# Masked heads of a fused attention and MLP kernel: the layout of the value products, the homes of the turned probabilities, and who scales the output

## The chip, the cores and the metric

The kernel runs on one core of a Trainium2 chip. The metric is the device time of a whole execution in microseconds; shown are runs of the kernel before, with median, lowest and highest, and the profile of one execution.

## What is computed

Three models in a row: bucketed ("hashed") attention over 16 heads, an MLP with token mixing, and four causal experts with gates. Only the first is touched:

```python
# q, k, v: (2, 8, 768, 64); proj: (64, 6)
q_bits = (einsum('bhsd,dk->bhsk', q, proj) > 0); k_bits likewise
mask = bucket(q_bits)[..., :, None] == bucket(k_bits)[..., None, :]
scores = where(mask, q @ k.T / 8, -1e9)
attn = exp(scores - max(scores)); attn = attn / (sum(attn) + 1e-9)
x = attn @ v              # heads side by side: (2, 768, 512)
x = mlp(mix(x)); out = experts(x)
```

## The kernel before, in words

Engines are TensorE (PE), VectorE (DVE), ScalarE (ACT), GpSimd (POOL) and SyncE (SP, which issues the DMAs). The order of work on each is written out by hand; they meet only at semaphores. `hashed_attention` runs the 16 heads through `run_heads`: two heads, a loop over i = 1 to 6 with two heads a turn, then the rest. Each engine has a `head(h, p)`, one stage (p = h % 2); a stage holds the scores of head h, the end of head h-1, and preparation of head h+1.

One head has 768 queries and keys, in six tiles of 128 queries. `scores` (L345, L346) makes tile j, 128 x 768, in one of two slots of psS; `score_slot` picks it so that the hash fits into the same rotation. The masks come as extra rows of the score product: `hash_both` (L318) multiplies q and k by the projection into a score slot (`hash_slot`), `make_bits` (L546, DVE) turns signs into rows of bits, and SP spreads these by four DMAs (L279). DVE takes the row maximum from the slot (`row_max`, L519) and in `scale_and_bias` makes a scale (0 or 1, L528) and a bias (L529); ACT's `exp` (L441) reads the slot and writes one of three probs tiles. PE transposes the tile in six pieces (`transposes`, L359) into the two banks of psT; ACT turns the first bank into pt (L450), DVE the second (L536). pt is one tile of 128 x 6 x 768 for all heads.

`value_products(h, p, c)` (L376) multiplies v by the query half c of pt. v has 64 columns, so it fills half of PE's columns: key tiles alternate between the column halves, even ones on partitions 0 to 63 of psO bank c, odd ones on 64 to 127. So each bank holds two partial sums. `copy_output` (ACT, L457) brings bank c to o_t, `fold` (L387) transposes it back into the bank by three 128 x 128 pieces, `add_halves` (DVE, L563) adds the two partial sums into o_sum, and POOL's `normalise` (L671) multiplies by the reciprocal of the row sums into X. All of that is done twice a head, c = 0 and 1.

PE's order of a stage, which the others' orders follow:

```python
scores(h, p, 0); transposes(h - 1, 1 - p, 4); hash_both(h + 1, 1 - p); value_products(h - 1, 1 - p, 0)
scores(h, p, 1); transposes(h - 1, 1 - p, 5); early_mix(h)
scores(h, p, 2); fold(h - 1, 1 - p, 0); transposes(h, p, 0)
scores(h, p, 3); value_products(h - 1, 1 - p, 1); early_sum(h); transposes(h, p, 1)
scores(h, p, 4); transposes(h, p, 2); scores(h, p, 5); transposes(h, p, 3); fold(h - 1, 1 - p, 1)
```

A score tile waits until exp has read its slot; so does the hash. Besides the turns, ACT rounds q (`round_q`, `copy_q`), POOL scales q, rounds k and splits both. SP's `next_loads` loads q and k of head h+2 (L244), places the bits of head h+1, and loads v (L247) once the value products of two heads ago are done. Behind the last head's loads SP issues the mixer's inputs and the MLP's weights (`load_mlp_weights`, L1758 to L1766): w1 and w2 come in four chunks of four of the 16 tiles. After the heads, `mix_tokens` mixes the tokens of both batches (the first already in the last stage, `early_mix`), and `channel_mlp` starts.

Of the kernel before, what the change touches and what calls it, by code (L numbers as in the profile page):

```python
# [14 lines left out]
F32 = mybir.dt.float32  # L15
# [118 lines left out]
def hashed_attention(nc, mix, mlp, heads_home, load_mixer, load_mlp_weights, mixer_in, u_s, v_rep, v_hhll, g_hlhl, part, qk_2, v_n, proj_2, con, psS, psT, psO, X):  # L134
# [13 lines left out]
    with ExitStack() as ctx:  # L148
# [8 lines left out]
        with nc.sbuf_tensor("pt", [P, QT, S], F32) as pt:  # L157
# [4 lines left out]
        o_t = sb("o_t", [P, S])  # L162
        o_sum = sb("o_sum", [P, QT, D])
        negmax = sb("negmax", [P, 2, QT])
# [35 lines left out]
        sum_done = sem("sum_done")  # L200
# [14 lines left out]

        def score_slot(p, j):

            return (7 * p + j + (j > 0)) % 2

        def hash_slot(p):  # L220

            return (7 * (1 - p) + 1) % 2
# [40 lines left out]
        mix_tensor, mix_scalar, mix_vector, mix_gpsimd, u_split = mix(ctx, norm_done, sum_done, v_split, g_split)  # L263
        mlp_preset, mlp_sync, mlp_tensor, mlp_scalar, mlp_vector, mlp_gpsimd = mlp(ctx, mlp_home, u_split)
        build_constants(nc, ctx, con, start_loads)
        with nc.Block() as block:
            @block.sync
            def _(sp):
# [36 lines left out]
                load_mlp_weights(sp)  # L305
# [3 lines left out]
            def _(pe):  # L309
                def hash_both(h, p):  # L310

                    if not exists(h):
                        return
                    wait_q(pe, h, p)
                    if low_bound(h, 2):
                        pe.wait_ge(exp_done, 6 * (h - 1))
                    for c in range(2):
                        last = nc.tensor.matmul(psS[c * D:(c + 1) * D, hash_slot(p), 0, 0:HALF], pj[:],  # L318
                                                raw[p][:, c * HALF:(c + 1) * HALF], start=True, stop=True)
                    last.then_inc(hashed, 1)  # L320

                def scores(h, p, j):
                    if not exists(h):
                        return
                    slot = score_slot(p, j)
                    if j == 0:
# [3 lines left out]
                        if low_bound(h, 1):  # L330
                            pe.wait_ge(k_split, h)
                            pe.wait_ge(exp_done, 6 * h - 1)
# [30 lines left out]
                def value_products(h, p, c):  # L363
# [9 lines left out]
                    q = slice(c * HALF, (c + 1) * HALF)  # L373
# [6 lines left out]
                def fold(h, p, c):  # L380
# [3 lines left out]
                    pe.wait_ge(o_ready, 2 * h + c + 1)  # L384
                    for n in range(TH):
                        j = TH * c + n
                        last = nc.tensor.transpose(psO[:, c, n * P:(n + 1) * P], o_t[:, j * P:(j + 1) * P], con["ident"][:])  # L387
                    last.then_inc(fold_done, 1)

                def early_mix(h):  # L390

                    if last_stage(h):
                        pe.wait_ge(mixer_in, 5 * 16)
                        pe.wait_ge(norm_done, 2 * NH)
# [15 lines left out]
                def head(h, p):  # L410
# [3 lines left out]
                    value_products(h - 1, 1 - p, 0)  # L414
# [21 lines left out]
            def _(act):  # L436
                def exp(h, p, j):
                    if not exists(h):
                        return
                    act.wait_ge(bias_ready, 6 * h + j + 1)  # L440
                    nc.scalar.activation(probs[j % 3][:].rearrange("p (c n) -> p c n", c=2),  # L441
                                         psS[:, score_slot(p, j), :, 0:HALF],
# [3 lines left out]
                def turn(h, p, j):  # L446
# [3 lines left out]
                    nc.scalar.activation(pt[:, 0:TH, j * P:(j + 1) * P], psT[:, 0, 0:HALF].rearrange("p (t q) -> p t q", q=P),  # L450
                                         ACT.Copy).then_inc(turned[0], 1)

                def copy_output(h, p, c):
                    if not exists(h):
                        return
                    act.wait_ge(pv_done, 2 * h + c + 1)
                    nc.scalar.activation(o_t[:, c * HALF:(c + 1) * HALF], psO[:, c, 0:HALF],  # L457
                                         ACT.Copy).then_inc(o_ready, 1)
# [24 lines left out]
                def head(h, p):  # L483
                    turn(h - 1, 1 - p, 4)
                    exp(h, p, 0)
                    round_q(h + 1, 1 - p)
                    copy_output(h - 1, 1 - p, 0)
# [6 lines left out]
                    exp(h, p, 1)  # L494
                    turn(h, p, 0)
                    exp(h, p, 2)
# [3 lines left out]
                    copy_output(h - 1, 1 - p, 1)  # L500
# [4 lines left out]
                    exp(h, p, 4)  # L505
# [8 lines left out]
            def _(dve):  # L514
                def row_max(h, p, j):
# [3 lines left out]
                    nc.vector.tensor_reduce(negmax[:, p, j:j + 1], psS[:, score_slot(p, j), :, 0:HALF], AXIS.XY,  # L519
# [1337 lines left out]
```

## Time and profile before

| | |
|---|---|
| median of 3 runs | 695.64 us (694.75 to 696.90) |
| span of the profiled execution | 693.2 us, from its first to its last instruction |
| PE, DVE, ACT, POOL busy, share of the span | 96%, 52%, 57%, 42% |
| mean granted clock of PE | 0.997 of full speed |
| bytes read and written in HBM | 26.75 and 3.15 MB |

The record gives the profiled execution's span; the time that the runs report has what lies around the span as well, and its median is 2.4 us above it. In a timeline each line has the start, the duration, the engine, the line of the kernel, the operation, the tiles (out<-in), shapes and the number of instructions; a bracket gives idle time of the engine before it and what ended it. A duration begins with the instruction's data fetch and overlaps its neighbours'; what a group costs the engine is read from start to start.

### The profile page before, as it was taken

The page shows a single profiled execution, that of the slowest core. Times are in us where ns is not written, and L with a number is a line of the kernel's source. Part 1 is how long each engine was busy: PE and PEld are TensorE (multiplying, and loading weights), DVE is VectorE, ACT ScalarE, POOL GpSimd, SP SyncE. Part 2 cuts the span into 40 slices and gives each one's busy share as a digit, 9 for nine tenths or more (in the row PEclk, how much of TensorE's full clock was granted, in tenths as well). Part 3 has the DMA queues.
Part 4 walks back from the last instruction along what each step waited for, and adds up shares of the span by engine and source line. Part 5 has one row for each costly group of instructions (what it writes and reads, how often), then busy time and mean ns, then how long its engine had stood idle before and what let it go on. Part 6 is the DMA issues. An engine that isn't in the chain of part 4 may idle for free. (4 is left out here: it accounts for less than half of the span.)

```text
span 693.2 us, 11887 instructions
## 1 busy us (share of the span) xinstructions
PE 666.4 (96%) x3770; PEld 530.7 (77%) x3770; DVE 363.1 (52%) x839; ACT 395.2 (57%) x802; POOL 291.3 (42%) x257
## 2 busy tenths in 40 slices
PE   6899999999999999999999999999999999999987
PEld 4677667677767658888888888888888978888866
DVE  5787878878787857111141111411113778886582
ACT  5777777777777767333353333433334667676574
POOL 7345454454545013644456444565454012332120
PEclk9999999999999999999999999999999999999999
DMA  4122112123210595000000000000000000000102
GB/s 163 53 90 89 63 62 64 61 70 100 71 61 19 142 337 142 1 0 0 0 0 0 0 0 0 0 0 0 0 0 9 23 1 1 1 1 30 62 2 92
DMA packets 26924, 31.36 MB, mean 45 GB/s; under 512 B 9664, under 2 KB 20880, under 8 KB 26896
## 3 DMA queue, kind: packets, MB, share of 16 engines
q1 hardware_dynamic: 26896, 31.01, 14.3%
q8 instruction: 15, 0.25, 0.1%
q14 instruction: 13, 0.11, 0.0%
HBM read 26.75 MB, written 3.15 MB: 43 GB/s over the span
## 5 line engine op out<-in xcount | busy, mean ns | idle before, releaser
L924 DVE SCALAR_TENSOR_TENSOR hid_l<-psT,hid_h 128x512 fp32r<-128x512 f32 x48 | 33.2, 691 | 207.0 <-ACT hid_h L904 207.0
L441 ACT ACTIVATE probs<-psS,scale_bias 128x768 f32<-128x768 f32 x96 | 95.2, 992 | 31.8 <-DVE scale_bias L529 31.4
L519 DVE TENSOR_REDUCE negmax<-psS 128x1 f32<-128x768 f32 x96 | 91.6, 954 | 30.1 <-PE psS L346 27.6
L955 POOL TENSOR_TENSOR w_l<-w_raw,w_h 128x512 fp32r<-128x512 f32 x48 | 61.7, 1284 | 95.6 <-ACT w_h L893 95.6
L359 PE MATMUL psT<-ident,probs 128*128 128x128 f32 x576 | 84.2, 278 | 3.7 <-ACT pt L450 1.8
L359 PEld LDWEIGHTS psT<-ident,probs 128*128 128x128 f32 x576 | 67.2, 141 | 20.5 <-issue 9.6
L904 ACT ACTIVATE hid_h<-psT 128x512 fp32r<-128x512 f32 x48 | 28.8, 600 | 93.7 <-PE psT L854 93.7
L345 PE MATMUL psS<-k_hh,q_lh 128*128 128x384 f32 x192 | 74.5, 388 | 4.9 <-ACT probs L441 1.7
L960 POOL TENSOR_TENSOR w_l<-w_raw,w_h 128x512 fp32r<-128x512 f32 x48 | 61.9, 1290 | 34.1 <-ACT w_h L897 34.1
L854 PE MATMUL psT<-x_h,w_h 128*128 x192 | 74.8, 390 | 0.1
L854 PE MATMUL psT<-x_h,w_l 128*128 x192 | 74.7, 389 | 0.0
L868 PE MATMUL psS<-hid_h,w_h 128*128 128x512 f32 x192 | 74.7, 389 | 0.0
L868 PE MATMUL psS<-hid_l,w_h 128*128 128x512 f32 x192 | 74.7, 389 | 0.0
L868 PE MATMUL psS<-hid_h,w_l 128*128 128x512 f32 x192 | 74.7, 389 | 0.0
L854 PE MATMUL psT<-x_l,w_h 128*128 x192 | 74.7, 389 | 0.0
L897 ACT ACTIVATE w_h<-w_raw 128x512 fp32r (+1 forms) x48 | 30.3, 631 | 72.2 <-PE psS L868 72.2
L376 PE MATMUL psO<-pt,raw_v 128*64 128x384 f32 x384 | 68.5, 491 | 0.0
L346 PE MATMUL psS<-k_lb,q_hb 76*128 76x384 f32 x192 | 65.7, 342 | 0.0
L536 DVE COPY pt<-psT 128x384 f32<-128x384 f32 x96 | 52.8, 550 | 20.3 <-PE psT L359 20.2
L450 ACT ACTIVATE pt<-psT 128x384 f32<-128x384 f32 x96 | 46.7, 486 | 20.3 <-PE psT L359 19.5
L671 POOL TENSOR_TENSOR X<-o_sum,rinv 128x192 f32 (+1 forms) x32 | 16.2, 507 | 86.5 <-DVE o_sum L563 86.5
L345 PEld LDWEIGHTS psS<-k_hh,q_lh 128*128 128x128 f32 x192 | 36.7, 191 | 20.1 <-ACT probs L441 10.2
(185 smaller groups left out, 1402.0 us busy)
## 6 DMA issues: line engine op xcount, KB each, us to landing
raw<-qk SPq DMA_DIRECT2D x15, 768.0 KB, 4.7
w_raw<-w SPq DMA_DIRECT2D x16, 256.0 KB, 7.0
w_raw<-w SPq DMA_DIRECT2D x4, 1024.0 KB, 8.8
raw_v<-v_n SPq DMA_DIRECT2D x16, 192.0 KB, 2.4
out<-wqk_raw SPq DMA_DIRECT2D x11, 256.0 KB, 2.0
raw<-qk SPq DMA_DIRECT2D x2, 384.0 KB, 3.4
q_hb<-bits SPq DMA_DIRECT2D x30, 18.0 KB
k_lb<-bits SPq DMA_DIRECT2D x30, 18.0 KB
```

The source lines that it names most:

```text
L345: nc.tensor.matmul(psS[:, slot, c, 0:HALF], q_lh[p][:, q], k_hh[p][:, k], start=True, stop=False)
L346: last = nc.tensor.matmul(psS[:, slot, c, 0:HALF], q_hb[p][0:KB, q], k_lb[p][0:KB, k], start=False, stop=True)
L359: last = nc.tensor.transpose(psT[:, c, n * P:(n + 1) * P], probs[j % 3][:, kt * P:(kt + 1) * P], con["ident"][:])
L376: last = nc.tensor.matmul(psO[side * D:(side + 1) * D, c, 0:HALF], raw_v[p][:, kt, :], pt[:, kt, q], start=(kt < 2), stop=(kt >= QT - 2))
L441: nc.scalar.activation(probs[j % 3][:].rearrange("p (c n) -> p c n", c=2), psS[:, score_slot(p, j), :, 0:HALF], ACT.Exp, bias=scale_bias[: ...
L450: nc.scalar.activation(pt[:, 0:TH, j * P:(j + 1) * P], psT[:, 0, 0:HALF].rearrange("p (t q) -> p t q", q=P), ACT.Copy).then_inc(turned[0], 1)
L519: nc.vector.tensor_reduce(negmax[:, p, j:j + 1], psS[:, score_slot(p, j), :, 0:HALF], AXIS.XY, ALU.max, negate=True).then_inc(rowmax_ready, 1)
L536: nc.vector.tensor_copy(pt[:, TH:QT, j * P:(j + 1) * P], psT[:, 1, 0:HALF].rearrange("p (t q) -> p t q", q=P)).then_inc(turned[1], 1)
L854: last = nc.tensor.matmul(psT[:, s, 0:TOK], w[s][:, dt, :], u[:, dt, tok], start=(dt == 0 and m == 0), stop=(dt == DT - 1 and m == 2))
L868: last = nc.tensor.matmul(y[dt], w[s][:, dt, :], h[s][:], start=(begins and m == 0), stop=(ends and m == 2))
L955: nc.gpsimd.tensor_tensor(w1_l[s][:], w1_raw[:, f, :, :], w1_h[s][:].bitcast(F32), ALU.subtract).then_inc(w1_split, 1)
L960: nc.gpsimd.tensor_tensor(w2_l[s][:].rearrange("p a b -> p (a b)"), w2_raw[:, f, :], w2_h[s][:].rearrange("p a b -> p (a b)").bitcast(F32) ...
```

## The change

- The query halves, and no longer the key tiles, lie in the column halves: half 0 on partitions 0 to 63 of psO bank 0 and half 1 on 64 to 127, each summed over all six key tiles. A block c now holds the key tiles 3c to 3c+2 for both halves, and waits for the turns of one engine alone.
- So there is one copy of the output and one fold of three pieces a head, no sum of halves, and no o_sum. DVE's new `normalise` reads the folded bank and writes X, scaled by the reciprocals; POOL's is gone.
- pt has two homes, by head parity; the even heads' home lies in w1_raw, tiles 7 to 15. SP waits with chunks 1 to 3 of the weights for the value products of head 14.
- The hash goes to psO bank 1, and score slots are j % 2.
- Scale and bias come from one DVE instruction, from a pair (1, -max) in `row`.
- The orders of all engines change: value blocks behind S2 and T1, S4 directly behind S3, the fold between S5 and T3; exp 4 ahead of the copy, with a wait for T1's transposes, since its probs tile is read by these; `round_q` behind exp 1; `make_bits` behind the turn of tile 5.

The diff, cut to its core:

```diff
+        pt = [early_pt, late_pt]
@@ SP, load_mlp_weights(sp, home_free=pv_done, count=2 * (LAST - 1))
+                if c == 1:
+                    sp.wait_ge(home_free, count)
+        early_pt = w1_raw[:, FT - QT * S // C:, :, :].rearrange(...)
@@ PE, hash_both
-                    if low_bound(h, 2):
-                        pe.wait_ge(exp_done, 6 * (h - 1))
+                    if low_bound(h, 1):
+                        pe.wait_ge(bits_made, h)
-                        last = nc.tensor.matmul(psS[c * D:(c + 1) * D, hash_slot(p), 0, 0:HALF], pj[:],
+                        last = nc.tensor.matmul(psO[c * D:(c + 1) * D, 1, 0:HALF], pj[:],
@@ PE, scores
-                    slot = score_slot(p, j)
+                    slot = j % 2
-                    elif j == 1:
-                        pe.wait_ge(exp_done, 6 * h + 1)
-                    elif j == 2:
-                        if below(h, LAST - 1):
-                            pe.wait_ge(bits_made, h + 2)
-                    else:
+                    if low_bound(h, 1) or j >= 2:
                         pe.wait_ge(exp_done, 6 * h + j - 1)
@@ PE, value_products(h, p, c)
-                    for part in turned:
-                        pe.wait_ge(part, 6 * h + TH * (c + 1))
+                    pe.wait_ge(turned[c], 6 * (h + 1))
-                    if low_bound(h, 1):
-                        pe.wait_ge(sum_done, 2 * h - 1 + c)
+                        if low_bound(h, 1):
+                            pe.wait_ge(norm_done, h)
-                    for kt in range(QT):
-                        side = kt % 2
-                        last = nc.tensor.matmul(psO[side * D:(side + 1) * D, c, 0:HALF], raw_v[p][:, kt, :], pt[:, kt, q],
-                                                start=(kt < 2), stop=(kt >= QT - 2))
+                    for kt in range(TH * c, TH * (c + 1)):
+                        for side in range(2):
+                            last = nc.tensor.matmul(psO[side * D:(side + 1) * D, 0, 0:HALF], raw_v[p][:, kt, :],
+                                                    pt[p][:, kt, side * HALF:(side + 1) * HALF],
+                                                    start=(kt == 0), stop=(kt == QT - 1))
@@ PE, head
                     scores(h, p, 0)
                     transposes(h - 1, 1 - p, 4)
                     hash_both(h + 1, 1 - p)
-                    value_products(h - 1, 1 - p, 0)
                     scores(h, p, 1)
                     transposes(h - 1, 1 - p, 5)
                     early_mix(h)
                     scores(h, p, 2)
-                    fold(h - 1, 1 - p, 0)
+                    value_products(h - 1, 1 - p, 0)
                     transposes(h, p, 0)
                     scores(h, p, 3)
+                    scores(h, p, 4)
+                    transposes(h, p, 1)
                     value_products(h - 1, 1 - p, 1)
                     early_sum(h)
-                    transposes(h, p, 1)
-                    scores(h, p, 4)
                     transposes(h, p, 2)
                     scores(h, p, 5)
+                    fold(h - 1, 1 - p)
                     transposes(h, p, 3)
-                    fold(h - 1, 1 - p, 1)
@@ ACT, exp and head
+                    if j == 4:
+                        act.wait_ge(t_ready, 12 * h + 4)
+                turn(h-1,4); exp 0; turn(h-1,5); exp 1; round_q(h+1); exp 2; turn 0; copy_q(h+1); exp 3; turn 1;
+                exp 4; copy_output(h-1); turn 2; turn 3; exp 5
@@ DVE, scale_and_bias
-                    nc.vector.tensor_scalar(scale_bias[:, p, j, 0:1], row, BIG / 2, None, ALU.is_lt)
-                    nc.vector.tensor_scalar(scale_bias[:, p, j, 1:2], row, BIG / 2, row, ALU.is_lt,
-                                            ALU.mult).then_inc(bias_ready, 1)
+                    nc.vector.scalar_tensor_tensor(out=scale_bias[:, p, j, :], in0=row[:, p, j, 1:2].to_broadcast([P, 2]),
+                                                   scalar=BIG / 2, in1=row[:, p, j, :], op0=ALU.is_lt,
+                                                   op1=ALU.mult).then_inc(bias_ready, 1)
@@ DVE, add_halves becomes normalise
-                    nc.vector.tensor_reduce(o_sum[:, TH * c:TH * (c + 1), :],
-                                            psO[:, c, 0:HALF].rearrange("p (t a d) -> p t d a", a=2, d=D),
-                                            AXIS.X, ALU.add).then_inc(sum_done, 1)
+                    nc.vector.tensor_tensor(X[:, :, h, :].rearrange("p (a n) d -> p n a d", a=2),
+                                            psO[:, 0, 0:HALF].rearrange("p (n a d) -> p n a d", a=2, d=D),
+                                            rinv[:, p, :].rearrange("p (a n) -> p n a", a=2).unsqueeze(3).to_broadcast([P, TH, 2, D]),
+                                            ALU.mult).then_inc(norm_done, 1)
@@ DVE, head (row_factors = row_max, scale_and_bias)
+                row_factors 0; turn(h-1,4); normalise(h-2); row_factors 1; turn(h-1,5); make_bits(h+1); row_factors 2; turn 0;
+                row_factors 3; row_factors 4; reciprocals(h-1); turn 1; turn 2; row_factors 5; turn 3
@@ POOL
-                    normalise(h - 2, p, 1)
-                    normalise(h - 1, 1 - p, 0)
```

The orders of ACT and DVE are written in one line each here.

## Rows read from the trace of the kernel before

**Rows 1.** Timeline of PE, hash: start, us, line, tiles, count.

```profile
24.56 0.87 PE L318 MATMUL psS<-raw,pj 128*64 128x384 f32 x4 [0.19 <-ACT probs L441]
...
129.91 0.87 PE L318 MATMUL psS<-raw,pj 128*64 128x384 f32 x4
```

**Rows 2.** Busy by stretch: PE, PEld, DVE, ACT, POOL, clock, DMA, GB/s.

```profile
9.28:22.60 13.32, 10.05 (x52) 8.22 (x53) 8.80 (x20) 8.17 (x16) 8.04 (x6) 0.87 0.42 139
...
233.37:247.58 14.21, 13.98 (x92) 10.18 (x90) 11.37 (x29) 9.99 (x21) 1.01 (x2) 1.00 0.87 244
```

**Rows 3.** Timeline of PE through one stage.

```profile
113.00 0.45 PE L345 MATMUL psS<-k_hh,q_lh 128*128 128x384 f32 x1
...
113.82 0.82 PE L359 MATMUL psT<-ident,probs 128*128 128x128 f32 x6
114.73 0.87 PE L318 MATMUL psS<-raw,pj 128*64 128x384 f32 x4
115.40 2.13 PE L376 MATMUL psO<-pt,raw_v 128*64 128x384 f32 x12
117.46 0.44 PE L345 MATMUL psS<-k_hh,q_lh 128*128 128x384 f32 x1
...
118.27 0.82 PE L359 MATMUL psT<-ident,probs 128*128 128x128 f32 x6
118.85 0.42 PE L345 MATMUL psS<-k_hh,q_lh 128*128 128x384 f32 x1
...
119.65 0.49 PE L387 MATMUL psO<-ident,o_t 128*128 128x128 f32 x3
119.97 0.83 PE L359 MATMUL psT<-ident,probs 128*128 128x128 f32 x6
120.91 0.45 PE L345 MATMUL psS<-k_hh,q_lh 128*128 128x384 f32 x1
...
121.81 2.16 PE L376 MATMUL psO<-pt,raw_v 128*64 128x384 f32 x12
123.90 0.87 PE L359 MATMUL psT<-ident,probs 128*128 128x128 f32 x6
...
126.69 1.17 PE L359 MATMUL psT<-ident,probs 128*128 128x128 f32 x6
127.69 0.49 PE L387 MATMUL psO<-ident,o_t 128*128 128x128 f32 x3
```

**Rows 4.** Timeline of DVE and ACT behind the second score tile.

```profile
118.47 0.96 DVE L519 TENSOR_REDUCE negmax<-psS 128x1 f32<-128x768 f32 x1 [1.37 <-PE psS L346]
119.47 0.15 DVE L528 TENSOR_SCALAR scale_bias<-negmax 128x1 f32<-128x1 f32 x1
119.54 0.20 DVE L529 TENSOR_SCALAR scale_bias<-negmax 128x1 f32<-128x1 f32 x1
...
119.78 0.99 ACT L441 ACTIVATE probs<-psS,scale_bias 128x768 f32<-128x768 f32 x1 [0.48 <-DVE scale_bias L529]
```

**Rows 5.** Groups by line, shapes apart: busy us, mean ns, idle before.

```profile
L376 PE MATMUL psO<-pt,raw_v 128*64 128x384 f32 x384 | 68.5, 491 | 0.0
L536 DVE COPY pt<-psT 128x384 f32<-128x384 f32 x96 | 52.8, 550 | 20.3 <-PE psT L359 20.2
L457 ACT ACTIVATE o_t<-psO 128x384 f32<-128x384 f32 x32 | 15.6, 488 | 9.5 <-PE psO L376 9.5
L546 DVE TENSOR_SCALAR bits<-psS,least,factor 128x384 f32<-128x384 f32 x16 | 10.7, 668 | 1.6 <-PE psS L318 1.5
L764 DVE TENSOR_TENSOR x_l<-psT,x_h 128x384 fp32r<-128x384 f32 x8 | 4.2, 555 | 1.4 <-ACT x_h L754 1.4
```

**Rows 6.** Timeline of SP's issues behind the heads, and the MLP's first rounding.

```profile
229.36 0.34 SPq L247 DMA_DIRECT2D raw_v<-v_n  x1
...
238.97 5.20 SPq L1765 DMA_DIRECT2D w_raw<-w  x4
...
273.68 0.62 ACT L893 ACTIVATE w_h<-w_raw 128x512 fp32r<-128x512 f32 x1
```

More of the change, by code:

```diff
@@ L131, in _, with hashed_attention @@
             act.wait_ge(rounded, 1)
-def hashed_attention(nc, mix, mlp, heads_home, load_mixer, load_mlp_weights, mixer_in, u_s, v_rep, v_hhll, g_hlhl, part, qk_2, v_n, proj_2, con, psS, psT, psO, X):
+def hashed_attention(nc, mix, mlp, heads_home, early_pt, load_mixer, load_mlp_weights, mixer_in, u_s, v_rep, v_hhll, g_hlhl, part, qk_2, v_n, proj_2, con, psS, psT, psO, X):
     LAST = HEADS
@@ L161, in hashed_attention @@
         sb("pt_rest", [P, QT * S - (4 + DT) * TOK])
-        o_t = sb("o_t", [P, S])
-        o_sum = sb("o_sum", [P, QT, D])
-        negmax = sb("negmax", [P, 2, QT])
+        o_t = sb("o_t", [P, HALF])
+        row = sb("one_and_negmax", [P, 2, QT, 2])
         scale_bias = sb("scale_bias", [P, 2, QT, 2])
@@ L494, in head @@
                     exp(h, p, 1)
+                    round_q(h + 1, 1 - p)
+                    exp(h, p, 2)
                     turn(h, p, 0)
-                    exp(h, p, 2)
                     copy_q(h + 1, 1 - p)
@@ L499, in head @@
                     turn(h, p, 1)
-                    copy_output(h - 1, 1 - p, 1)
+                    exp(h, p, 4)
+                    copy_output(h - 1, 1 - p)
                     if last_stage(h):
@@ L504, in head @@
                     turn(h, p, 2)
-                    exp(h, p, 4)
                     turn(h, p, 3)
@@ L545, in make_bits @@
                         dve.wait_ge(bits_placed, 64 * h)
-                    nc.vector.tensor_scalar(bits[:], psS[:, hash_slot(p), 0, 0:HALF], least[:], factor[:],
+                    nc.vector.tensor_scalar(bits[:], psO[:, 1, 0:HALF], least[:], factor[:],
                                             ALU.is_ge, ALU.mult).then_inc(bits_made, 1)
@@ L572, in prologue @@
                                             ).then_inc(negated, 1)
+                    nc.vector.memset(row[:], 1.0)
                     nc.vector.memset(least[:], 0.0)
@@ L593, in prologue, with row_factors @@
                                             ALU.subtract).then_inc(first_k_split, 1)
+                def row_factors(h, p, j):
+                    row_max(h, p, j)
+                    scale_and_bias(h, p, j)
                 def head(h, p):
-                    row_max(h, p, 0)
-                    scale_and_bias(h, p, 0)
-                    add_halves(h - 2, p, 1)
+                    row_factors(h, p, 0)
                     turn(h - 1, 1 - p, 4)
-                    make_bits(h + 1, 1 - p)
-                    reciprocals(h - 1, 1 - p)
-                    row_max(h, p, 1)
-                    scale_and_bias(h, p, 1)
+                    normalise(h - 2, p)
+                    row_factors(h, p, 1)
                     turn(h - 1, 1 - p, 5)
@@ L608, in head @@
                                                 ALU.subtract).then_inc(v_split, 1)
-                    row_max(h, p, 2)
-                    scale_and_bias(h, p, 2)
+                    make_bits(h + 1, 1 - p)
+                    row_factors(h, p, 2)
                     turn(h, p, 0)
-                    row_max(h, p, 3)
-                    scale_and_bias(h, p, 3)
-                    add_halves(h - 1, 1 - p, 0)
+                    row_factors(h, p, 3)
+                    row_factors(h, p, 4)
+                    reciprocals(h - 1, 1 - p)
                     turn(h, p, 1)
-                    row_max(h, p, 4)
-                    scale_and_bias(h, p, 4)
                     turn(h, p, 2)
-                    row_max(h, p, 5)
-                    scale_and_bias(h, p, 5)
+                    row_factors(h, p, 5)
                     turn(h, p, 3)
@@ L683, in head, with mix_tokens @@
                     split_q(h + 1, 1 - p)
-                    normalise(h - 2, p, 1)
-                    normalise(h - 1, 1 - p, 0)
-                run_heads(pool, prologue, head, LAST + 2)
+                run_heads(pool, prologue, head, LAST)
                 mix_gpsimd(pool)
                 mlp_gpsimd(pool)
-def mix_tokens(nc, ctx, norm_done, sum_done, first_v_split, first_g_split, u_s, v_hhll, g_hlhl, part, con, psS, psT, psO, X, u_h, u_l, w1_raw, w2_raw, w_in, parts):
+def mix_tokens(nc, ctx, norm_done, first_v_split, first_g_split, u_s, v_hhll, g_hlhl, part, con, psS, psT, psO, X, u_h, u_l, w1_raw, w2_raw, w_in, parts):
     def sb(name, shape, dt=F32):
@@ L1754, in load_mixer, with load_mlp_weights @@
                 sp.dma_start(v_rep[n * R:(n + 1) * R, :], V).then_inc(mixer_in, 16)
-        def load_mlp_weights(sp):
+        def load_mlp_weights(sp, home_free, count):
             sp.dma_start(wvg_raw[:, :, E * D:], w_gate.rearrange("(t p) e -> p t e", p=P)).then_inc(wvg_in, 16)
```

69 lines of the change are left out of this document (23 added, 46 removed).

## The prediction

> **What bounds the kernel now.** I read the page first, then the starts of the hashes and a table of busy time by stretch, then the timeline of TensorE (PE) through one head, and last the other engines beside it. The page shows PE busy for 96% of the span, VectorE (DVE) and ScalarE (ACT) for little over half (the table above). Busy matmuls are pipelined and their ends are modelled, so 96% doesn't yet say that PE is the limit. The hashes, one a head, give the pitch: 24.56 to 129.91 is seven heads, 15.05 us each; from 114.73 to 129.91 it is 15.18, since every second stage begins a new turn of the loop [rows 1, 3]; the others take 14.96. A table by stretch adds the first stage (13.32 us from S0 to the next S0, clock 0.87) and the last full one (14.21), in which no next head is hashed [rows 2]. Only these stages, 9.28 to 247.58 us, and the 12 us behind them run changed code; the rest of the 693.2 us is the token mixer, the MLP and the experts, whose code stays.
>
> The starts of PE's groups over one stage say what a group costs when nothing holds it [rows 3]. I call the stage's score tiles S0 to S5 and its transposes T0 to T5 (T4 and T5 are those of the head before). A score tile that isn't held takes 0.80 us (118.85 to 119.65), a transpose group 0.58 (118.27 to 118.85), the hash of two column halves 0.67, a fold block 0.32 (119.65 to 119.97), a block of value products 2.06 (115.40 to 117.46) or 2.09 (121.81 to 123.90). Against these, the stage has three gaps. T4 begins at 113.82 and the hash only at 114.73: 0.33 too late; the hash writes a score slot and waits until the last exp of the head before has read it. T0 begins at 119.97, S3 at 120.91: 0.36 too late; S3 wants the slot that exp 1 reads. T3 begins at 126.69, the fold at 127.69: 0.42 too late; T3's group lasts 1.17 us in place of 0.83 since its second half waits for DVE's turn 2. Together 1.11 us of 14.96. So PE isn't full: two score slots serve seven users a head, the hash among them, and the slot chain decides three times a stage.
>
> That chain can be read whole [rows 3, 4]: S1 starts at 117.46, its row maximum at 118.47, exp at 119.78, S3 at 120.91: 3.45 us from a score tile to the next in its slot, if neither DVE nor ACT is busy elsewhere.
>
> **What the change removes.** (1) One fold block a head: 0.32 us of PE. One output copy and one reduce go as well, 0.49 us of ACT [rows 5] and some 0.55 of DVE, and both POOL multiplications. These engines have room, so only the fold's 0.32 counts. (2) The hash leaves the score slots for the free bank of psO. Its 0.33 gap goes, except for what it costs to enter column halves: S3 to the value products takes 0.90 (120.91 to 121.81) where S0 to T4, which also began after a wait, takes 0.82, so 0.08 for entering. It gives 0.25. (3) The slots alternate strictly by tile and S4 is drawn up behind S3; the gaps before S3 and in T3, 0.36 and 0.42, go if no other wait takes their place (below).
>
> **What it adds on PE.** The value products no longer follow the hash; there are three stretches in column halves a stage in place of two. Entering costs 0.08. Leaving: the 12 matmuls of a block to what follows take 2.09, and three times the 0.67 of the hash, which four matmuls take with column halves on both sides, is 2.01; so 0.05 to 0.08, and since part of the 0.67 may itself be a switch I allow up to 0.15. One more stretch thus costs 0.13 to 0.23; I take 0.2. This matters for a rule that speaks against the change. The Trainium skill, "TensorEngine Tiling (Array Packing)", section Key Properties, says that changing the tiling mode, other than changing the tile, drains TensorE. The rows above agree that a switch costs something; by a free switch the time would come out 3 us lower than my sum, 673.4. The value products themselves stay: 12 matmuls of 384 columns a block, alternating halves, before and after.
>
> Net by stage: 0.32 + 0.25 + 0.36 + 0.42 - 0.20 = 1.15 us, a pitch of 13.80.
>
> **Do other waits come instead?** I lay the new order out by those durations, S0 of a stage at 0: T4 0.80, hash 1.46, S1 2.25, T5 3.05, S2 3.62, first value block 4.52, T0 6.61, S3 7.18, S4 7.95, T1 8.75, second value block 9.41, T2 11.50, S5 12.07, fold 12.87, T3 13.20, next S0 at 13.8. The chain from a score tile to the next in its slot is 3.45 us, less about 0.07 since the two small DVE instructions start 0.07 apart [rows 4] and become one (a one-instruction price that no row has; its bounds are one such row alone, 0.15, and both in a row, 0.27 with the start-up between them). So 3.38. The intervals in the new order: S0 to S2 3.62, S1 to S3 4.93, S2 to S4 4.33, S3 to S5 4.89, S4 to S0 5.85, S5 to S1 3.98. All are longer, the first by 0.24. What delays a row maximum on DVE comes on top. A turn there takes 0.55 and make_bits 0.67 [rows 5], each overlapping the next by some 0.07; row maximum and factor 1.13. So DVE's order is: factors 0 (1.02 to 2.15), turn 4, the multiplication into X until 3.10, factors 1 from 3.27, turn 5, make_bits, and factors 2 from 5.47 where its scores stood ready at 4.64. That delay of 0.83 leaves S4 a margin of 4.33 - 3.38 - 0.83 = 0.12. It is the tightest place of the stage. Turn 3 on DVE is late by some 0.05 for T4's second half. The others have 0.25 or more: turn 5 on ACT before the first value block (ready 4.2, wanted 4.52), turn 0 before T1 (8.33, 8.75), turn 1 on DVE before T2's second half (11.5, 11.78), the copy of the output before the fold (second block ends 11.6, copied by 12.3, wanted 12.87), turn 2 before T3 (12.84, 13.20).
>
> The multiplication into X is DVE work that no row shows: 128x384 from PSUM times a broadcast column. A two-operand instruction of that shape from PSUM takes 0.555 [rows 5]; I take 0.55, lower bound 0.49 (ACT's copy of that tile), upper bound 0.96 (DVE's row maximum over twice the elements [rows 4]). Beyond 0.55 + 0.17 + 0.12 it holds S4.
>
> Waits that the change adds: exp 4 waits for T1's transposes, which PE ends by 9.4, while ACT comes to exp 4 at 10.8; behind it on ACT stand the copy, turns 2 and 3, exp 5. Rounding q moves behind exp 1 and ends near 6.2, so POOL has the split queries by 8.1 of 13.8. The hash bits are made 3 us later, by 5.5; four DMA issues of some 0.75 follow on SP, and two more microseconds for landing still end before the next S0. SP then waits for the second value block (11.6), loads v and issues the load of the head after next; it lands, 4.7 us after its issue by the page, a stage before its hash. The multiplication waits for the fold and the reciprocals of two heads ago; both ended in the stage before.
>
> The second home for turned probabilities lies in the last 9 of 16 tiles of w1, so SP holds chunks 1 to 3 of the MLP weights until head 14's products end. Now chunk 1 is issued from 238.97, 9.6 us behind the last v load, and the MLP's loop begins to round with tile 2 at 273.68, two steps ahead of chunk 1's first tile [rows 6]. With 13.8 us stages head 14's products end near 227; the 7 us that SP takes over a chunk and some 9 to land put chunk 1 in place near 243, and the loop begins near 255. Price nothing; the cover is 12 us and more, and a microsecond beyond it would be one of PE's.
>
> **First and last stages.** Stage 0 has no value products. S1 now waits for exp 0; it needn't, as the hash has left its slot. Laying it out with the chain of 3.38 gives 11.2 in place of 13.32, but PE's clock was 0.87 there [rows 2], so I count 1.5 of the 2.1. Stage 15 has no hash: 13.8 less 0.67 and less the two switches, 0.2, is 12.9 against 14.21: 1.3. Behind it the chain from T4 to the mixer loses a reduce and a POOL step but has both value blocks behind the first mixing: laid out in the same way 12.1 in place of 12.27, 0.2.
>
> **How the numbers follow.** Stages 1 to 14: 14 x 1.15 = 16.1; with 1.5, 1.3 and 0.2 it is 19.1 us. The profiled execution would go from 693.2 to 674.1. The median of the runs shown, 695.64, lies 2.4 above that span; I keep the 2.4: **676.5 us**.
>
> **The rivals.**
> - DVE's queue becomes the limit: the multiplication, turn 5 and make_bits stand ahead of factors 2, and S4 waits. For: the margin is 0.12 us. Against: the prices of all but one are rows. At 0.96 us for the multiplication S4 is held 0.12 us a stage, 678; if small start-ups add half a microsecond, 684 to 688.
> - The slots were not what held PE, and its gaps come back at other places: only the fold is saved, 16 x 0.32 = 5.1 us, 690.5. Against: the three gaps end with the very event that the rows name.
> - Slower: the halves no longer overlap. Twelve matmuls of 0.49 us each [rows 5] fit into 2.1 us now only since they overlap, two halves at once; in the new order neighbours have the same weights, and 384 columns from two places of one tile. If the chip ran them one behind another a block would take some 3.9 us (twice 2.1, less the switches), 3.6 more a stage: 676.5 + 54 = 730. It turns the sign once a block costs over 2.67. Against: halves still alternate.
> - Switching halves is free and stage 0 gains all of its 2.1: 672 to 673, and less if S3 to S4 needs less than 0.80.
>
> Chances: forecast 0.60 (its own range 672 to 682); DVE's queue 0.20; only the fold 0.06; faster than 671, 0.04; within 0.3% (2.1 us, about what a measurement of this kernel can tell from no change), 0.03, where several small waits eat the gain; slower 0.07. Range 670 to 689: it takes in the bounds of switching and of the multiplication and most of the queue's cases. Faster 0.90, same 0.03, slower 0.07.
>
> **What would show it.** Right: a pitch near 13.8; the hash within 0.7 of T4's start; S3 within 0.6 of T0's; T3 in 0.83; PE back to back from S0 to T3. Wrong: idle time before S4 that ends with exp (the queue), value blocks of over 2.3 us (overlap), a PE that waits for the weights after 250 us, or a multiplication over 0.8 us.

## The result, and the profile after

| | before | after |
|---|---|---|
| median | 695.65 us (694.75 to 696.90, 4 runs) | 684.10 us (682.95 to 687.23, 4 runs) |
| ratio | | 0.9839, 95% interval 0.982 to 0.9857 |
| span of the profiled execution | 693.2 us | 681.8 us |

The kernel is 11.5 us faster: the sign is the forecast one, the time lies inside the range of 670 to 689 though outside the forecast's own 672 to 682, and the gain is 0.6 of the 19.1 us that the sum gave. From the MLP's first matmul to the end the two kernels take the same, 423.15 and 423.02 us, so all of the difference lies ahead of it. By PE's rows it falls into three pieces.

Up to the hash of head 2: 24.56 before [rows 1], 24.58 after. The first stage shows no gain; PE's clock has a part in that, which e1 brings out below.

From there to the hash of the last head, thirteen pitches. The starts of the hashes on PE in the kernel after:

```profile
24.58 0.87 PE L309 MATMUL psO<-raw,pj 128*64 128x384 f32 x4
...
110.23 0.87 PE L309 MATMUL psO<-raw,pj 128*64 128x384 f32 x4
124.51 0.87 PE L309 MATMUL psO<-raw,pj 128*64 128x384 f32 x4
...
210.16 0.87 PE L309 MATMUL psO<-raw,pj 128*64 128x384 f32 x4
```

185.58 us for thirteen heads is 14.28 each (15.04 before), and it is 14.28 in every stage, with a new turn of the loop or without. 13 x 0.76 is 9.9 us; the sum had 15.0.

From there to the mixer's first tile: 38.41 us against 39.77, 1.4 us where the sum had 2.4.

PE through one stage of the kernel after, cut, to be held against [rows 3] (start, us, line, tiles):

```profile
107.51 0.49 PE L370 MATMUL psO<-ident,o_t 128*128 128x128 f32 x3
107.83 0.82 PE L344 MATMUL psT<-ident,probs 128*128 128x128 f32 x6
108.41 0.42 PE L330 MATMUL psS<-k_hh,q_lh 128*128 128x384 f32 x1
...
109.21 1.10 PE L344 MATMUL psT<-ident,probs 128*128 128x128 f32 x6
110.23 0.87 PE L309 MATMUL psO<-raw,pj 128*64 128x384 f32 x4
111.03 0.45 PE L330 MATMUL psS<-k_hh,q_lh 128*128 128x384 f32 x1
...
111.85 0.82 PE L344 MATMUL psT<-ident,probs 128*128 128x128 f32 x6
112.42 0.42 PE L330 MATMUL psS<-k_hh,q_lh 128*128 128x384 f32 x1
...
113.32 2.16 PE L359 MATMUL psO<-w_raw,raw_v 128*64 128x384 f32 x12
115.40 0.87 PE L344 MATMUL psT<-ident,probs 128*128 128x128 f32 x6
116.03 0.42 PE L330 MATMUL psS<-k_hh,q_lh 128*128 128x384 f32 x1
```

The three gaps of before are gone: T0 to S3 takes 0.63, T3 lasts 0.82, and the hash waits for no exp. One group is late instead. T4 lasts 1.10 us in place of 0.82, and the hash begins 1.02 behind it. T4's second half waits for DVE's turn 3, the copy of 109.16, which PE's weight load at 109.75 names. Here are DVE and, below it, POOL and that weight load, sorted by engine:

```profile
107.71 0.96 DVE L501 TENSOR_REDUCE one_and_negmax<-psS 128x1 f32<-128x768 f32 x1 [0.15 <-PE psS L331]
108.70 0.54 DVE L509 SCALAR_TENSOR_TENSOR scale_bias<-one_and_negmax 128x2 f32<-128x2 f32 x1
109.16 0.55 DVE L517 COPY w_raw<-psT 128x384 f32<-128x384 f32 x1
109.62 0.94 DVE L501 TENSOR_REDUCE one_and_negmax<-psS 128x1 f32<-128x768 f32 x1
110.60 0.53 DVE L509 SCALAR_TENSOR_TENSOR scale_bias<-one_and_negmax 128x2 f32<-128x2 f32 x1
...
107.75 1.47 POOL L625 TENSOR_TENSOR k_hh<-raw,one 128x768 fp32r<-128x768 f32 x1 [3.40 <-PE psS L331]
109.30 1.81 POOL L632 TENSOR_TENSOR k_lb<-raw,k_hh 64x768 fp32r<-64x768 f32 x1
...
109.75 0.31 PEld L344 LDWEIGHTS psT<-ident,probs 128*128 128x128 f32 x3 [0.29 <-DVE w_raw L517]
```

The joined instruction for scale and bias (L509) works on two elements a partition. It lasts 0.54 us, from 108.70 to 109.24, and POOL's rounding of the keys ends at 109.22. The next one lasts to 111.13, and POOL's next instruction ends at 111.11. Over the whole trace 45 of its 96 instances last 0.40 to 0.66 us; each of these begins while a POOL instruction runs, and each ends 0.01 to 0.03 us behind it. The others last 0.16, and none of them begins beside a POOL instruction. The long ones exceed that by 17.7 us together. The mean in the groups by line (busy us, mean ns | idle before):

```profile
L509 DVE SCALAR_TENSOR_TENSOR scale_bias<-one_and_negmax 128x2 f32<-128x2 f32 x96 | 33.1, 345 | 3.3
```

Why all pitches are alike can be read too: POOL may round the next keys once S5 has been computed, so it starts with the row maximum of S5 (107.75 and 107.71) and takes 1.47 us; the factors of S5 are caught in 14 of the 16 heads. So the hash comes at a fixed distance behind S5, 3.51 us in the stage above (106.72 to 110.23). In the next one a new turn of the loop delays S0 by 0.21, T4 is held by only 0.06, and the distance is 3.53 (120.98 to 124.51): T4 shows its full delay only in every other stage.

### The profile page after: what moved, and what is told of

It is laid out like the page before. It is cut to its first block and busy times, and to the rows that moved or that the text cites. A ratio compares the mean times of both kernels' runs of the same rounds, so it can differ in the third digit from the quotient of the medians.

```text
span 681.8 us, 11479 instructions
## 1 busy us (share of the span) xinstructions
PE 660.0 (97%) x3722; PEld 523.5 (77%) x3722; DVE 362.5 (53%) x728; ACT 383.2 (56%) x786; POOL 276.0 (40%) x225
## 5 line engine op out<-in xcount | busy, mean ns | idle before, releaser
L889 DVE SCALAR_TENSOR_TENSOR hid_l<-psT,hid_h 128x512 fp32r<-128x512 f32 x48 | 33.2, 692 | 207.0 <-ACT hid_h L869 207.0
L501 DVE TENSOR_REDUCE one_and_negmax<-psS 128x1 f32<-128x768 f32 x96 | 91.5, 953 | 7.7 <-PE psS L331 6.5
L330 PE MATMUL psS<-k_hh,q_lh 128*128 128x384 f32 x192 | 72.8, 379 | 1.9 <-ACT probs L425 1.9
L331 PE MATMUL psS<-k_lb,q_hb 76*128 76x384 f32 x192 | 65.6, 342 | 0.0
L640 POOL TENSOR_TENSOR q_lh<-q,q_hb 64x768 fp32r<-64x768 f32 x16 | 29.4, 1836 | 59.2 <-ACT q_hb L449 59.1
L1664 POOL TENSOR_TENSOR ek_hh<-ek_hh,one 64x384 fp32r<-64x384 f32 x14 | 11.5, 823 | 79.7 <-DVE ek_ll L988 79.7
L819 PEld LDWEIGHTS psT<-x_h,w_h 128*128 128x128 f32 x192 | 36.1, 188 | 7.8 <-issue 0.3
L833 PEld LDWEIGHTS psS<-hid_l,w_h 128*128 128x128 f32 x192 | 36.1, 188 | 7.6
```

The source lines that it names most:

```text
L330: nc.tensor.matmul(psS[:, slot, c, 0:HALF], q_lh[p][:, q], k_hh[p][:, k], start=True, stop=False)
L331: last = nc.tensor.matmul(psS[:, slot, c, 0:HALF], q_hb[p][0:KB, q], k_lb[p][0:KB, k], start=False, stop=True)
L501: nc.vector.tensor_reduce(row[:, p, j, 1:2], psS[:, j % 2, :, 0:HALF], AXIS.XY, ALU.max, negate=True).then_inc(rowmax_ready, 1)
L819: last = nc.tensor.matmul(psT[:, s, 0:TOK], w[s][:, dt, :], u[:, dt, tok], start=(dt == 0 and m == 0), stop=(dt == DT - 1 and m == 2))
L833: last = nc.tensor.matmul(y[dt], w[s][:, dt, :], h[s][:], start=(begins and m == 0), stop=(ends and m == 2))
L889: nc.vector.scalar_tensor_tensor(out=hid_l[s][:], in0=psT[:, s, 0:TOK], scalar=0.0, in1=hid_h[s][:].bitcast(F32), op0=ALU.max, op1=ALU.sub ...
```

## The experiments

Theory A: the joined instruction has two operands in SBUF and can't begin while POOL's instruction runs; its hold delays turn 3, that delays T4, and the pitch with it. Theory B: the pitch is PE's own groups, dearer than the sum had them, and the long factors lie off the path. The Trainium skill, "SBUF — State Buffer", section Who interferes with whom, speaks for A: a DVE instruction with two SBUF inputs contends with a GpSimd instruction that reads SBUF, and the one that is issued second is blocked until the other ends. The rows above agree with it. The older pair of instructions takes one tensor from SBUF, the second of them with a scalar per partition from SBUF beside it.

A third reading, that POOL holds this kind of instruction whatever its operands, can be settled from the same trace. The MLP has a scalar_tensor_tensor as well (L889), whose first tensor lies in PSUM. Three of its 48 instances begin while a POOL instruction that reads SBUF has 0.46 to 0.47 us left, and they take 0.69 us like all the others. One of them, and POOL beside it:

```profile
264.37 1.30 POOL L934 TENSOR_TENSOR u_full<-x_h,x_l 128x512 f32 x1
265.20 0.69 DVE L889 SCALAR_TENSOR_TENSOR hid_l<-psT,hid_h 128x512 fp32r<-128x512 f32 x1 [1.95 <-ACT hid_h L869]
```

So the kind of instruction isn't the reason; the second tensor in SBUF is what sets the joined one apart.

**e1: the two small instructions again**

```diff
-                    nc.vector.scalar_tensor_tensor(out=scale_bias[:, p, j, :], in0=row[:, p, j, 1:2].to_broadcast([P, 2]),
-                                                   scalar=BIG / 2, in1=row[:, p, j, :], op0=ALU.is_lt,
-                                                   op1=ALU.mult).then_inc(bias_ready, 1)
+                    top = row[:, p, j, 1:2]
+                    nc.vector.tensor_scalar(scale_bias[:, p, j, 0:1], top, BIG / 2, None, ALU.is_lt)
+                    nc.vector.tensor_scalar(scale_bias[:, p, j, 1:2], top, BIG / 2, top, ALU.is_lt,
+                                            ALU.mult).then_inc(bias_ready, 1)
```

> The changed kernel with scale and bias again from two one-operand DVE instructions; all else as changed. Theory A (the joined instruction, which has two SBUF operands, can't begin while POOL's instruction runs: 45 of its 96 last 0.40 to 0.66 us and end 0.01 to 0.03 us behind a POOL instruction): no factor instruction lasts over 0.21 us; T4's second half (1.10 us for the group in place of 0.82) isn't held; the pitch falls from 14.28 to about 13.95, stage 0 by some 1.5 us, the time by 5 to 7 us, to 677 to 679. Theory B (the pitch is PE's own groups, dearer than I summed: switches, transposes behind value products; the long factors are off the path): the time stays at 684, or is 1 us longer by the 0.07 us of a second instruction in six chains a stage.

Measured: 679.42 us (679.38 to 679.43), 0.9764 of before (0.9745 to 0.9783), 4.7 us below the changed kernel. This is the fastest kernel of the study. The pitch is 14.02, with a new turn of the loop 14.06 to 14.13, and the hash of head 2 begins at 22.86, 1.7 us earlier. PE at T4 in e1:

```profile
119.69 0.43 PE L330 MATMUL psS<-k_hh,q_lh 128*128 128x384 f32 x1
...
120.48 0.82 PE L344 MATMUL psT<-ident,probs 128*128 128x128 f32 x6
121.23 0.87 PE L309 MATMUL psO<-raw,pj 128*64 128x384 f32 x4
122.03 0.44 PE L330 MATMUL psS<-k_hh,q_lh 128*128 128x384 f32 x1
```

T4 lasts 0.82 and the hash follows after 0.75. The second of the small instructions takes 201 to 206 ns in all of its 96 instances, with POOL running beside it or not (group by line):

```profile
L511 DVE TENSOR_SCALAR scale_bias<-one_and_negmax 128x1 f32<-128x1 f32 x96 | 19.5, 203 | 0.0
```

A is right, and its price of 5 to 7 us was a little too high.

Not all of the 4.7 us is the hold. The windows of the first stage show why (of after, then of e1; the column behind POOL is PE's granted clock):

```profile
19.20:22.60 3.40, 3.38 (x16) 3.30 (x17) 1.33 (x3) 1.38 (x4) 0.51 (x1) 0.55 0.76 250
...
19.20:22.60 3.40, 3.27 (x25) 2.92 (x24) 2.52 (x6) 2.19 (x5) 1.88 (x2) 1.00 0.55 210
```

In the profiled execution of the changed kernel PE's clock is 0.55 there, near its lower level of 1.2 GHz, and one matmul of the scores' second term (L331) takes 0.52 in place of 0.34. The same groups, T2, S5 and T3 up to the start of S0, take 3.40 us (19.22 to 22.62) and 1.98 in e1 (19.00 to 20.98): 1.4 of the 1.7 us. PE had idled before it for 1.19 us in the one and for 1.20 in the other, so the rows don't tell what brings the lower clock. By the executions: the single one of the changed kernel whose mean clock was 1.00 took 682.95, and all four of e1 were at 1.00. Like for like the hold costs 682.95 - 679.42 = 3.5 us, of which the thirteen pitches hold 13 x 0.23 = 3.0.

**e5: the joined instruction, but POOL's key work cut short**

```diff
-                    nc.gpsimd.tensor_tensor(k_hh[p][:], raw[p][:, S:2 * S], con["one"][:].to_broadcast([P, S]),
+                    n = 8 if low_bound(h, 2) else S
+                    nc.gpsimd.tensor_tensor(k_hh[p][:, 0:n], raw[p][:, S:S + n], con["one"][:].to_broadcast([P, n]),
...
-                    nc.gpsimd.tensor_tensor(k_lb[p][0:D, :], raw[p][0:D, S:2 * S], k_hh[p][0:D, :].bitcast(F32),
+                    nc.gpsimd.tensor_tensor(k_lb[p][0:D, 0:n], raw[p][0:D, S:S + n], k_hh[p][0:D, 0:n].bitcast(F32),
```

> The changed kernel with its joined instruction, but POOL's two key instructions a stage (rounding, splitting) work on 8 of 768 columns from head 2 on; the rest of the split keys is left out, so the keys of heads 0 and 1 stand in for the others'. Theory A (the joined instruction waits for a running POOL instruction): factors 5 and factors 0 last 0.16 us, as they do where POOL is idle, T4 isn't held, and the time falls by 4 to 6 us, to 678 to 680, like e1, although the DVE instruction is the changed kernel's own; factors 3, beside POOL's scaling of q, still last 0.55 to 0.65. Theory B (what e1 gave back lies in the two small instructions themselves and not in POOL): 684, no change.

Measured: 681.17 us (679.90 to 682.31), 2.9 us below the changed kernel and 1.2 above the expected band. The same DVE instruction is now held 17 times in place of 45, 14 of them the factors 3 that were expected to stay held (0.56 to 0.66), and the pitch is 14.0 to 14.2, as in e1; T4 to the hash takes 0.75.

```profile
L509 DVE SCALAR_TENSOR_TENSOR scale_bias<-one_and_negmax 128x2 f32<-128x2 f32 x96 | 23.2, 241 | 3.3
```

So it is POOL's work that holds it, not the instruction's own length. The 1.7 us to e1 lie at the start: from the hash of head 1 to that of head 2 it takes 14.29 where e1 takes 12.70. Heads 0 and 1 have whole keys, but most of it is the clock again: 0.52 in that window, and 3.56 us for the groups that take 1.98 in e1. The execution of e5 whose mean clock was 1.00 took 679.90.

**e4: POOL's key work behind the factors**

```diff
-                        pool.wait_ge(scores_ready, 6 * (h - 1))
+                        pool.wait_ge(bias_ready, 6 * (h - 1))
                     nc.gpsimd.tensor_tensor(k_hh[p][:], ...
```

> The changed kernel with the joined instruction, but POOL's rounding of the keys waits for the factors of S5 in place of its scores: the same work, so one POOL instruction a stage no longer meets the joined instruction. Theory A: factors 5 last 0.16 us, turn 3 comes 0.38 us earlier, T4 isn't held by it; the keys' second POOL instruction then runs into factors 0, as now. 2 to 5 us faster than the changed kernel, if factors 0 don't become the hold. Theory B: no change.

Measured: 686.71 us (685.49 to 691.41), 2.6 us above the changed kernel; expected was a gain. The three executions whose mean clock was 1.00 took 685.49 to 686.22, against 682.95. The profiled one, at 691.28, has PE's clock at 0.50 to 0.53 from 22 to 28 us, so only its steady stages are read here. In them factors 5 are free and T4 lasts 0.82, but pitches of 14.2 and 15.2 alternate, and the trace shows where the hold went (DVE, POOL, PE):

```profile
130.11 1.73 DVE L509 SCALAR_TENSOR_TENSOR scale_bias<-one_and_negmax 128x2 f32<-128x2 f32 x1
...
130.00 1.81 POOL L632 TENSOR_TENSOR k_lb<-raw,k_hh 64x768 fp32r<-64x768 f32 x1
...
131.27 0.49 PE L344 MATMUL psT<-ident,probs 128*128 128x128 f32 x3
132.36 0.55 PE L344 MATMUL psT<-ident,probs 128*128 128x128 f32 x3 [0.59 <-DVE pt L517]
```

Factors 0 come 0.11 us behind the start of POOL's longer instruction and wait for all of it; T5's halves are 1.09 us apart. The mechanism is A's, the clause "if factors 0 don't become the hold" decided, and I had put the likelier case the wrong way round. How long a hold lasts depends on the moment: it is what is left of POOL's instruction.

**e2: the kernel before with the joined instruction**

```diff
-                    nc.vector.tensor_scalar(scale_bias[:, p, j, 0:1], row, BIG / 2, None, ALU.is_lt)
-                    nc.vector.tensor_scalar(scale_bias[:, p, j, 1:2], row, BIG / 2, row, ALU.is_lt,
-                                            ALU.mult).then_inc(bias_ready, 1)
+                    nc.vector.scalar_tensor_tensor(out=scale_bias[:, p, j, :], ...)   # as in the changed kernel
```

> The kernel before, with scale and bias from the one joined DVE instruction and nothing else of the change. Theory A: each one that is issued while a POOL instruction runs is held to its end; three a head are, by some 0.4 us, and in the kernel before the slot chain is on PE's path, so 3 to 10 us slower (698 to 705). Theory B: 0.07 us shorter chains three times a stage, 0 to 3 us faster (693 to 695.7).

Measured: 694.20 us (693.50 to 695.38), 0.9977 of before (0.9964 to 0.9990): a little faster, as B had it, and A's 3 to 10 us slower is wrong. The holds are there, but 26 in place of 45 and 7.1 us in all in place of 17.7: factors 5 come 1.13 us behind POOL's start in place of 0.95, so they are held by 0.19, and every other stage's factors 0 by 0.32. In the stages without a new turn of the loop T0 to S3 falls from 0.94 to at most 0.86 and T3 to the fold from 1.00 to 0.91, while T4 to the hash rises from 0.91 to 1.03; the pitch falls from 14.96 to 14.85. That a hold exists doesn't say what it costs in the end; here the shorter chains outweigh it.

**e3: the hash beside the value products** (with e1's two instructions)

```diff
                     transposes(h - 1, 1 - p, 4)
-                    hash_both(h + 1, 1 - p)
...
                     scores(h, p, 2)
+                    hash_both(h + 1, 1 - p)
                     value_products(h - 1, 1 - p, 0)
```

On DVE `make_bits` moves behind factors 2.

> As e1, and the hash moved on PE from behind T4 to just ahead of the first value block, with the hash bits made behind factors 2: two stretches in column halves a stage in place of three, the same matmuls. If one entering and leaving costs the 0.2 us of the prediction: 3 us faster than e1. If it costs what the rows of the changed kernel suggest (T4 to hash 0.23 over a bare transpose group, T1 to the value block 0.17, leaving 0.05 to 0.1): up to 5 us faster. If a switch costs nothing: the same as e1.

Measured: 684.62 us (684.01 to 685.17), 5.2 us above e1 where 0 to 5 below were expected. PE from S0 to the value products:

```profile
108.75 0.42 PE L330 MATMUL psS<-k_hh,q_lh 128*128 128x384 f32 x1
...
109.55 0.83 PE L344 MATMUL psT<-ident,probs 128*128 128x128 f32 x6
110.48 0.44 PE L330 MATMUL psS<-k_hh,q_lh 128*128 128x384 f32 x1
...
111.29 0.82 PE L344 MATMUL psT<-ident,probs 128*128 128x128 f32 x6
112.18 0.44 PE L330 MATMUL psS<-k_hh,q_lh 128*128 128x384 f32 x1
...
113.08 0.87 PE L309 MATMUL psO<-raw,pj 128*64 128x384 f32 x4
113.78 2.10 PE L359 MATMUL psO<-w_raw,raw_v 128*64 128x384 f32 x12
```

T4 to S1 is 0.93 and T5 to S2 0.89, where a bare group takes 0.58: S0 to S2 is 3.43, just the slot chain that [rows 3, 4] gave as 3.45. The hash was the filler that kept this interval longer than the chain. The two waits are 0.35 and 0.31 us; the pitch rose by 0.35 (14.37 against 14.02). So putting the hash beside the value block did give back 0.31: that is what one more stretch in column halves costs, and the prediction had 0.20. The hash takes 0.70 to a value block and 0.80 to a score tile, and T4 takes 0.75 to the hash in e1 where a transpose group takes 0.58 to a score tile: 0.10 and 0.17 make up 0.27 of the 0.31.

**e6 and e7: a fourth stretch, and the same in full width** (with e1's two instructions)

```diff
                     transposes(h, p, 2)
+                    for c in range(2):     # e6; e7: psO[:, 1, 400 + 8 * c:408 + 8 * c] and all 128 columns of ident
+                        nc.tensor.matmul(psO[c * D:(c + 1) * D, 1, 400:408], con["ident"][:, 0:D], con["ident"][:, 0:8],
+                                         start=True, stop=True)
                     scores(h, p, 5)
```

> As e1 (two small instructions), and PE does two matmuls of 8 columns more a stage between T2 and S5, one in each column half: a fourth stretch in column halves. Its neighbour e7 does the same two in full width, so the difference of the two is what entering and leaving costs. If a stretch costs the 0.2 us of the prediction: e6 is 3.4 us over e7 (17 stages); if 0.3, as e3's stage says (0.66 us of new waits, pitch longer by 0.35): 5 us; if a switch is free: e6 equals e7.

> As e1, and two matmuls of 8 columns more a stage between T2 and S5, in full width with the identity as weights. PE is full in e1, so every microsecond shows: four small matmul instructions and their weight loads, 0.2 to 0.5 us a stage, 683 to 688.

Measured: 686.14 us (685.95 to 687.21) and 687.32 (686.37 to 690.90). e6 isn't 3.4 or 5 us over e7 but below it by their medians, so the difference doesn't measure the switch: in halves the four small instructions overlap and take 0.21 to the next score tile, in full width 0.37. What the rows do give is the way in. In e6 T2 to the first small one takes 0.81 and in e7 0.71, against 0.63 for a T2 followed by S5 in e1: 0.18 into halves, 0.08 into full width.

```profile
120.25 0.88 PE L344 MATMUL psT<-ident,probs 128*128 128x128 f32 x6
121.06 0.29 PE L375 MATMUL psO<-ident 128*64 128x8 f32 x4
121.27 0.44 PE L330 MATMUL psS<-k_hh,q_lh 128*128 128x384 f32 x1
...
121.98 0.87 PE L344 MATMUL psT<-ident,probs 128*128 128x128 f32 x6
122.69 0.51 PE L375 MATMUL psO<-ident 128*128 128x8 f32 x4
123.06 0.42 PE L330 MATMUL psS<-k_hh,q_lh 128*128 128x384 f32 x1
```

(The first three are of e6, the others of e7.) Both kernels are some 7 us above e1 (6.7 and 7.9), most of it from pitches of 14.43 and 14.47 against 14.02: on a PE without waits every added tenth of a stage shows.

**e8: the joined instruction where POOL leaves it alone**

```diff
+                    if j in (1, 2, 4):
                         nc.vector.scalar_tensor_tensor(...)
+                    else:
+                        # the two small instructions of e1
```

> The changed kernel with the joined instruction for tiles 1, 2 and 4, where none of its instances was held by POOL, and the two small ones for tiles 0, 3 and 5. If PE's own groups set the pitch of e1 (no waits left on it), a chain that is 0.07 us shorter is worth nothing: 679.4, the same as e1 within 0.5. If the slot chain still held e1: up to 1.5 us faster than e1.

Measured: 679.59 us (679.54 to 680.18), the same as e1, with 2 of the 48 joined instructions held. A shorter slot chain is worth nothing there, as it would be if PE's groups set e1's pitch.

## Why the prediction was right in sign and too large

**Right.** The three gaps of before were waits on the slots and on turn 2, but for half of the hash's (below), and the new order removed them (T0 to S3 0.63, T3 0.82). The tightest place that I had named held: S4 follows S3 by 0.79 with no wait. The multiplication into X, priced at 0.55 within 0.49 to 0.96, takes 0.540 to 0.558. The value blocks stay at 2.08, so halves of one weight overlap like the old ones. The weights are in place in time: SP issues chunk 1 from 234.01, held by head 14 as forecast though 7 us later than I had it, and the MLP runs as before. Two counts of the layout, the chain of 3.45 and the filler between S0 and S2, came out again in e3 (3.43).

**Luck.** The time of 684.10 lies inside the range only because the range took in most of the DVE queue's cases, and 684 to 688 was the price of a wait at S4 that the trace doesn't show. Of the signs of being right, T3 in 0.82 came; S3 was 0.63 behind T0 and not within 0.6, the hash came 1.02 behind T4, the pitch was 14.28. None of the signs of being wrong came: no sign that I had named pointed at the instruction that failed.

**Wrong: the price of the joined instruction.** "A one-instruction price that no row has; its bounds are one such row alone, 0.15, and both in a row, 0.27": both ends were taken from the length of DVE instructions with one tensor operand, and I didn't ask what a second one in SBUF meets while POOL works. It took 0.16 where POOL was idle, inside the bounds, and up to 0.66 where it wasn't. In the steady stages that cost 0.23 us of pitch (14.28 against a mean of 14.05 in e1), 3.0 us in all, and 3.5 with the ends. The rival "DVE's queue becomes the limit" came true in kind, not in place: I had S4 held by the multiplication, and it was T4, held by turn 3 behind factors 5. The layout had turn 3 late by 0.05 for T4's second half; there a hold of 0.38 cost PE 0.28 in T4 wherever a new turn of the loop had not already delayed S0.

**Mis-sized: the switch, the first and the last stage.** e1 is the changed kernel with the hold removed, 2.9 us above 676.5. Its mean pitch is 14.05 in place of 15.05 - 1.15 = 13.90: 0.15 us, over fourteen stages 2.1. One more stretch in column halves costs 0.31 and not 0.20, and a transpose group behind a value block takes 0.63 and not 0.58 (115.40 to 116.03), which there is once more a stage. The trace of before already had the dearer way in. Where a new turn of the loop makes S0 late there, exp 5 has read the hash's slot 0.46 us before the hash begins (128.46 to 129.45), and T4 still takes 0.75 to the hash that [rows 1] show at 129.91:

```profile
129.16 0.82 PE L359 MATMUL psT<-ident,probs 128*128 128x128 f32 x6
```

So 0.17 of the hash's gap of 0.33 was the way into column halves, which I had at 0.08, and only 0.16 was a wait.

The last full stage I shortened by the hash's own time, to 12.9; it took 13.6 (13.7 in e1), and the chain behind it 12.35 in place of 12.1. PE there in the kernel after:

```profile
223.41 0.82 PE L344 MATMUL psT<-ident,probs 128*128 128x128 f32 x6
224.23 0.44 PE L330 MATMUL psS<-k_hh,q_lh 128*128 128x384 f32 x1
...
225.05 0.82 PE L344 MATMUL psT<-ident,probs 128*128 128x128 f32 x6
225.93 0.44 PE L330 MATMUL psS<-k_hh,q_lh 128*128 128x384 f32 x1
```

Without the hash between T4 and S1 the slot chain is the limit again: 0.82 and 0.88 in place of 0.58, the waits of e3. I had checked the intervals for the steady stage alone. In e1 these 0.8 us and the 2.1 are about its 2.9; the smaller terms cancel.

The first stage I laid out at 11.2 and counted at 11.8, 1.5 below 13.32. In e1, at full clock, it takes 11.71 (S0 at 9.27 to S0 at 20.98): the count came out and the layout was 0.5 short, since S2 and S4 wait 0.77 and 0.79 us for exps of ACT, and T2 1.20 for ACT's copy of turned probabilities. The changed kernel itself shows no gain there, but both profiled executions have a stretch at the lower clock in this stage, before at 13.0 to 17.0 (0.61 and 0.53 in its two halves), and no trace of before at full clock was taken. An estimate: the executions of before at a mean clock of 1.00 have spans of 692.8 to 693.1, 0.1 to 0.4 below the profiled one; if the lower clock cost before no more than that, the stage takes some 13 us there without it and the term is worth 1.2 to 1.5.

## What to carry to other kernels

Before joining two DVE instructions into one, count the tensors that the new one reads from SBUF. With two, POOL's tensor_tensor instructions held it here for the rest of their own length, 45 times out of 45, though it has two elements a partition; what that costs is decided by the waits that stand behind the moment. When a schedule is laid out by hand, do it for the first and the last stage too: work that looks like a cost may be the filler that hides a chain.

## What the runs showed of the hardware that I had not expected

A DVE instruction on 128 x 2 elements with two tensors in SBUF lasts 0.16 us alone and 0.40 to 0.66 us, in e4 up to 1.73, when it is issued during a POOL instruction; it ends 0.01 to 0.03 us behind it. Instructions with one SBUF tensor and a per-partition scalar from SBUF aren't held (201 to 206 ns in e1). Nor are those with one of two operands in PSUM: the multiplication into X never meets POOL in the changed kernel, but in e4 eight of its 16 begin inside a POOL instruction and take 0.545 to 0.547 us. One of them in e4:

```profile
86.66 1.82 POOL L632 TENSOR_TENSOR k_lb<-raw,k_hh 64x768 fp32r<-64x768 f32 x1
87.14 0.55 DVE L543 TENSOR_TENSOR X<-psO,rinv 128x384 f32 x1
```

PE's clock falls to near 0.5 for some 3 us of the first stage in some executions and not in others; it fell behind 1.19 us of idle PE in the changed kernel's trace and stayed at 1.00 behind 1.20 us in e1's, which makes 1.4 us between the two. A change from transposes into column halves costs PE 0.17 to 0.18 us, into full-width matmuls 0.08; the way from the hash's halves to a score tile takes 0.10 more than to another block in halves.
